# A group's triangular systems begun six steps ahead, inverses stored and loaded in separate steps, Gram stores on two queues

**Trace summary.** One profiled execution on the slowest core, in us unless ns is written; L12 is line 12 of the kernel. 1 busy time (PEld: TensorE's weight loads), 2 busy tenths in 40 slices (PEclk: granted clock), 3 DMA queues, 4 the chain that ended last, 5 costly groups with the idle time before them and its releaser, 6 DMA issues.

```text
span 1157.0 us, 28510 instructions
## 1 busy us (share of the span) xinstructions
PE 999.6 (86%) x11520; PEld 830.4 (72%) x11521; DVE 393.2 (34%) x1391; ACT 229.5 (20%) x625; POOL 143.3 (12%) x214
## 2 busy tenths in 40 slices
PE   4598989998989299999999995338899999999995
PEld 4388888887989178788787874225677777777883
DVE  2756363636321501010111100454453544536000
ACT  2133333323233021212121121000011111111111
POOL 2101010100000011222212221010101111011110
PEclk7759595959576589999999997555899999999998
DMA  7766565644251241111111111030331313314310
GB/s 189 175 149 145 144 151 143 152 124 126 83 153 38 73 130 35 35 35 54 62 35 35 35 35 28 2 131 8 131 123 36 123 49 132 123 29 144 133 39 14
DMA packets 96613, 103.53 MB, mean 89 GB/s; under 512 B 62185, under 2 KB 78711, under 8 KB 96512
## 3 DMA queue, kind: packets, MB, share of 16 engines
q1 hardware_dynamic: 80048, 56.31, 17.3%
q10 hardware_dynamic: 10000, 25.96, 8.4%
q0 software_dynamic: 6464, 19.78, 5.5%
HBM read 81.37 MB, written 21.05 MB: 89 GB/s over the span
## 4 chain that ended last, share of the span: by engine, by line
PE 69%; DVE 11%; DMA 8%; DVEq 4%; issue 3%; SPq 3%; POOL 1%; ACT 0%; POOLq 0%; ACTq 0%
PE M_ps L1176 31%; PE Y_ps L1176 26%; PE T_ps L1241 3%; PE T_ps L1176 3%; DVE outer L637 2%; DMA arena<-inverses 2%; PE Y_ps L1252 2%; DVE lane_inv L642 2%; DVEq L958 2%; SPq L357 2%; DMA inverses<-lane_inv 2%; PE Y_ps L1222 2%; PE T_ps L1348 1%; POOL lane_inv L484 1%; DMA rows_in<-x_rows,gather_now 1%
## 5 line engine op out<-in xcount | busy, mean ns | idle before, releaser
L1176 PE MATMUL M_ps<-xT,arena 128*128 128x128 f32 x2352 | 297.9, 284 | 1.3 <-SPq L415 0.7
L1176 PEld LDWEIGHTS M_ps<-xT,arena 128*128 128x128 f32 x2352 | 283.7, 197 | 14.4 <-SPq L415 1.3
L1176 PE MATMUL Y_ps<-arena,hiddenT 128*128 (+1 forms) x784 | 285.6, 500 | 0.0
L1176 PEld LDWEIGHTS Y_ps<-arena,hiddenT 128*128 128x128 f32 x784 | 139.8, 191 | 70.1 <-issue 0.6
L1123 ACT ACTIVATE hiddenT<-M_ps 128x512 f32<-128x512 f32 x98 | 58.5, 597 | 299.5 <-PE M_ps L1176 299.5
L1176 PEld LDWEIGHTS Y_ps<-chosen_b,reached 128*15 128x15 bf16 x1848 | 50.1, 88 | 47.4 <-DVE reached L726 42.6
L637 DVE SCALAR_TENSOR_TENSOR outer<-lane_inv,lane_scale,lane_gram 128x31 f32<-128x31 f32 (+15 forms) x186 | 74.7, 402 | 21.0 <-POOL lane_scale L479 6.7
L1176 PE MATMUL Y_ps<-chosen_b,reached 128*15 128x8 bf16 x1848 | 57.9, 166 | 25.5 <-DVE reached L726 25.5
L642 DVE TENSOR_TENSOR lane_inv<-lane_inv,outer 128x31 f32<-128x31 f32 (+15 forms) x186 | 63.8, 343 | 14.6 <-issue 0.9
L1176 PE MATMUL M_ps<-k_pad 96*64 96x64 f32 x768 | 40.9, 280 | 30.3 <-DMA k_pad<-k_pad_d 17.5
L1176 PE MATMUL M_ps<-R,arena 64*64 64x48 f32 x768 | 41.5, 262 | 23.7 <-DMA arena<-inverses 23.7
(11 more groups left out here) (201 smaller groups left out, 1039.4 us busy)
## 6 DMA issues: line engine op xcount, KB each, us to landing
arena<-w_d SPq DMA_DIRECT2D x20, 1536.0 KB, 7.4
q_pad<-q_pad_d ACTq DMA_DIRECT2D x22, 384.0 KB, 3.7
k_two<-k_two_d ACTq DMA_DIRECT2D x21, 384.0 KB, 4.2
k_pad<-k_pad_d SPq DMA_DIRECT2D x12, 384.0 KB, 7.4
k_pad<-k_pad_d ACTq DMA_DIRECT2D x12, 384.0 KB, 5.2
x_rows<-x_row SPq DMA_DIRECT2D x24, 192.0 KB, 2.6
v_raw<-v_d ACTq DMA_DIRECT2D x22, 192.0 KB, 2.9
gram<-gram_row SPq DMA_DIRECT2D x96, 32.0 KB, 1.7
```

What stands on the lines that cost most here:

```text
L1176: return nc.tensor.matmul(out, lhsT, rhs, start=start, stop=stop)
```

**Old kernel.**

- median of 3 runs: 1151.85 us (1149.66 to 1152.74)
- profiled execution, its own time: 1158.75 us
- its span: 1157.0 us
- attention part in the span: about 0 to 380 us
- PE busy in the span: 999.6 us (86%)
- DVE, columns of all six groups (L637 and L642): 74.7 and 63.8 us, 186 each
- M_ps matmuls, idle for the load into arena (TT): 23.7 us, 6 times, longest 4.6
- DMA share, 0 to 30, 90 to 120, 150 to 180 us: 0.80, 0.64, 0.65

**Computes.**

```python
B, H, S, D = 4, 8, 768, 48
for t in range(S):
    kt, vt, bt = k_n[:, :, t], v[:, :, t], beta[:, :, t, None]
    y[:, :, t] = einsum('bhd,bhde->bhe', q[:, :, t], state)
    v_old = einsum('bhde,bhd->bhe', state, kt)
    state = state + bt[..., None] * einsum('bhd,bhe->bhde', kt, vt - v_old)
x = y as 3072 rows of 384
x = moe(x, ...)     # 8 experts, the best one for each row
out = moe2(x, ...)  # 8 experts of 384 rows each, assigned in rounds by score
```

**Patch.** The elimination of a group starts one tile earlier on VectorE: pieces for tiles -2 and -1 come before the loop, and it ends with the group's second-to-last tile before its use. `turn_inverses` is split in two, stored in one tile and loaded in the next. Gram products are stored for eleven tiles ahead of the loop, half of the first four tiles' stores and all of the next seven's by ScalarE's queue. In the loop the Gram copy moves behind the state copies, and SyncE stores after `store_x`. Group 0's scaling goes from GpSimd to VectorE. Before the first `new_values`, `keep_busy` is cut in 28 and 12 with a wait for the stored inverses between.

```diff
+        def store_gram(engine, c, sequences):
+            engine.wait_ge(gram_ready, c + 1)
+            for b in sequences:
...
+        def scale_inverses(engine, g):
...
             for c in range(GS):
-                store_gram(c)
+                store_gram(sp, c, range(NB // 2))
             load_lanes(0)
...
-            for c in range(GS, AHEAD - 1):
-                store_gram(c)
-                if c % GS == GS - 1:
-                    load_lanes(c // GS)
+            load_lanes(1)
             sp.wait_ge(TT_cleared, 1)
-            turn_inverses(0)
+            store_inverses(0)
+            load_inverses(0)
             for c in range(TILES):
-                if c % GS == GS - 1 and c + 1 < TILES:
-                    turn_inverses((c + 1) // GS)
-                if c + AHEAD - 1 < TILES:
-                    store_gram(c + AHEAD - 1)
-                if (c + AHEAD) % GS == 0 and c + AHEAD <= TILES:
-                    load_lanes((c + AHEAD) // GS - 1)
+                if c % GS == GS - 2 and c // GS + 1 < GROUPS:
+                    store_inverses(c // GS + 1)
+                if c % GS == GS - 1 and c // GS + 1 < GROUPS:
+                    load_inverses(c // GS + 1)
                 if c > 0:
                     store_x(c - 1)
+                if c + AHEAD < TILES:
+                    store_gram(sp, c + AHEAD, range(NB))
+                    if (c + AHEAD) % GS == GS - 1:
+                        load_lanes((c + AHEAD) // GS)
...
             for g in range(GROUPS):
-                scale_inverses(g)
+                if g > 0:
+                    pool.wait_ge(grown, g + 1)
+                    scale_inverses(nc.gpsimd, g)
...
             def part(c, piece):
-                g, quarter = (c + GS + 1) // GS, (c + 1) % GS
+                g, quarter = (c + GS + 2) // GS, (c + 2) % GS
...
             eliminate(0, CH - 6, CH - 1).then_inc(grown, 1)
+            dve.drain()
+            scale_inverses(nc.vector, 0)
             scale_lanes(1)
...
-            for piece in range(len(SLOTS)):
-                part(-1, piece)
+            for c in (-2, -1):
+                for piece in range(len(SLOTS)):
+                    part(c, piece)
             for c in range(TILES):
...
+                if c % GS == 2 and (c + 6) // GS < GROUPS:
+                    scale_lanes((c + 6) // GS)
                 part(c, 0)
                 part(c, 1)
                 if c > 0:
                     token_logits(c - 1)
-                if c % GS == 2 and (c + 6) // GS < GROUPS:
-                    scale_lanes((c + 6) // GS)
...
             for c in range(GS):
                 copy_gram(c)
+                store_gram(act, c, range(NB // 2, NB))
             root_lanes(0)
-            for c in range(GS, AHEAD - 1):
+            for c in range(GS, AHEAD):
                 copy_gram(c)
+                store_gram(act, c, range(NB))
...
             for c in range(TILES):
-                if c + AHEAD - 1 < TILES:
-                    copy_gram(c + AHEAD - 1)
...
-                if c % GS == 2 and (c + 6) // GS < GROUPS:
-                    root_lanes((c + 6) // GS)
                 if c + 1 < TILES:
...
+                if c + AHEAD < TILES:
+                    copy_gram(c + AHEAD)
...
+                if c % GS == 1 and (c + 7) // GS < GROUPS:
+                    root_lanes((c + 7) // GS)
...
                     pe.wait_ge(nearly_solved, 1)
-                    keep_busy(X_ps[:], 34)
+                    keep_busy(X_ps[:], 28)
+                    pe.wait_ge(inv_out[0], 16)
+                    keep_busy(X_ps[:], 12)
```

More of the change, by code:

```diff
@@ L324, in load_values @@
             engine.dma_start(v_raw[:, c % 2, :, :].rearrange("p h d -> p (h d)"), v_d[c]).then_inc(v_in[c % 2], 16)
+        def store_gram(engine, c, sequences):
+            engine.wait_ge(gram_ready, c + 1)
+            for b in sequences:
+                lanes, own = slice(b * CH, (b + 1) * CH), slice(b % 2 * CH, (b % 2 + 1) * CH)
+                engine.dma_start(gram_d[c].rearrange("h p s -> p h s")[lanes], gram[lanes, c % 3, :, own]).then_inc(
+                    gram_out[c % 3], 16)
+        def scale_inverses(engine, g):
+            inv = lane_inv[:, g % 2, :, :]
+            engine.tensor_tensor(inv, inv, lane_scale[:, g % 2, :].unsqueeze(1).to_broadcast([P, CH, CH]),
+                                 ALU.mult).then_inc(inv_ready, 1)
         def bank(c):
@@ L331, in _ @@
         def _(sp):
[L332 to L337, removed]
             def load_lanes(g):
@@ L346, in load_lanes, with store_inverses @@
                              gram_d[GS * g:GS * g + GS].rearrange("c h (b t) s -> (c h b) (t s)", b=NB)).then_inc(lanes_in[g % 2], 16)
-            def turn_inverses(g):
+            def store_inverses(g):
                 sp.wait_ge(inv_ready, g + 1)
@@ L352, in turn_inverses, with load_inverses @@
                              lane_inv[:, g % 2, :, :].rearrange("p a b -> p (a b)")).then_inc(inv_out[g % 2], 16)
+            def load_inverses(g):
                 sp.wait_ge(inv_out[g % 2], 16 * (g // 2) + 16)
@@ L479, in square_scales @@
                 nc.gpsimd.tensor_tensor(scale, scale, lane_part[:], ALU.mult).then_inc(lane_scale_ready, 1)
[L481 to L485, removed]
             start_inverses(0)
```

**Estimate beforehand.** The prediction took TensorE and its clock to bound the attention part. Gains of about 21, 90 and 2 us, 113 less 22, made some 91 us; it forecast 1061 us, range 1045 to 1098.

**Effect.** The edit saved 5.1% of the run time.

| | before | changed |
|---|---|---|
| median | 1150.95 us (4 runs) | 1093.15 us (4 runs, 1091.33 to 1108.61) |
| ratio | | 0.9492, interval 0.9469 to 0.9514 |
| profiled execution, its own time | 1158.75 us | 1091.33 us |
| its span | 1157.0 us | 1089.5 us |
| last matmul of the attention part ends | 381.67 us | 310.02 us |

The ratio leaves out the run of 1108.61 us, which is counted as a slow one. The gain lies in the attention part, which ends 71.7 us earlier; what follows took 4.2 us longer.

What follows compares the result with a forecast made beforehand.

Steps and rivals of the forecast that it cites:

- The mechanism: Attention part: ending the elimination one tile earlier removes TensorE's waits for inverses, so its clock should stay up.
- The five waits in the loop should go: about 21 us.: Attention loop: scaling, store and load get over a full tile of 9.4 us, removing TensorE's waits, about 21 us.
- 2 tiles times 7.0 us and some 1.5 us of faster idle matmuls for each of six groups, about 90 us.: Attention groups: two tiles each at 9.4 instead of 16.4 us, plus faster idle matmuls; about 90 us gained.
- this wait at 5 us: Tile 1: waits for its R while VectorE does two quarters for group 1 ahead of the loop; 5 us lost.
- perhaps: Tile 1: a fall of the clock might come with the wait for R; no size of its own.
- the clock stays up when there is no long wait: Attention part: with TensorE never idle for long, the clock should stay up; basis of the about 90 us.
- The start gains about 2 us.: Ahead of the attention loop: the changed start was put at a gain of about 2 us.
- The DMA share ... I take 8 us for it.: Attention part: DMA share, already 1.16 in a fast stretch, would be high throughout; 8 us lost.
- The 5 us for VectorE in tiles without Gram products: Tiles without Gram products: VectorE would hold each for about 1 us; 5 us lost in all.
- The sum is 113 less 22: Whole kernel: gains of 113 us less 22 us of costs, some 91 us gained.

Runs made afterwards that it cites:

- the repetition: The changed kernel run once more, unaltered: 1077.97 us median of four runs, ratio 0.9356 (0.9332 to 0.9379).

**Why the prediction was right, and where its sizes were off.**

The prediction was 1061 us with a range of 1045 to 1098; the measured time is 1093.15 us, inside, near the upper end. The mechanism was right. The gain was put at 91 us, and 57.8 us were measured; that this still lay inside is in part luck, for one of eight runs of the changed kernel (1108.61 us) lay outside.

**The cause.** The change is faster because TensorE no longer idles in front of each group's first tile, so its clock doesn't fall there. Before, it idled 3.3 to 4.6 us at tiles 4, 8, 12, 16 and 20, the granted clock went from 1.00 (2.4 GHz) to 0.50 (1.2 GHz), and a tile took 16.4 us instead of 9.3 (14.3 instead of 8.1 without Gram products) until idle matmuls raised it two tiles later. Two kernels show it from both sides. With the elimination and the store of its inverses alone put back one tile later, all else of the change kept, the waits were back (21.7 us in five) and the time was that of before, ratio 1.001 (0.998 to 1.004). And the kernel before with idle matmuls in the same wait, so that nothing arrives earlier, ran at ratio 0.9443 (0.9392 to 0.9494), where the changed kernel ran at 0.9492 in one set of runs and 0.9356 in another. From tile 4's update of the state to tile 8's the kernel before took 58.3 us, this one 44.0 us and the changed one 39.4 us: of the 18.9 us gained in a group, 14.3 are the clock and 4.6 the wait. The Trainium skill, on the page "TensorE: Matmul & The Clock Gate", in the section on the HAM clock gate, says that the throttled state is the default and that activity releases it. The traces agree in part: dense idle matmuls raised the clock each time, but TensorE's ordinary work in tiles 4 and 5 of the kernel before, without a gap from 116.85 to 146.60 us, left it at 0.50.

**"The five waits in the loop should go: about 21 us."** Right; they were 21.0 us in the kernel before. No wait for the inverses is left in the loop; with the elimination put back they were 21.7 us.

**"2 tiles times 7.0 us and some 1.5 us of faster idle matmuls for each of six groups, about 90 us."** This is the term that was mis-sized, in three pieces. From tile 4's update to tile 8's the gain was 18.9 us where the terms with the wait made 19.7, so in a full group it was right. First, the 7.0 us was read from tiles with Gram products; without them a tile gains 6.2 us (14.3 to 8.1), and the idle matmuls gained less too. From tile 16's update to tile 20's the gain was 16.4 us in all (50.9 to 34.5), and some 10 us are missing in the three last groups. Second, the first group gained almost nothing (31.9 to 30.5 us from tile 0's update to tile 2's): VectorE's two quarters of the next elimination ahead of the loop held back `R`, the input of new_values that VectorE makes, for 3.9 us at tile 1, and the clock fell. The prediction had this wait at 5 us and the fall only as "perhaps"; the fall is the larger part, for the stretch took 30.5 us where the full clock with no wait gives 9.3 plus 11.3, 9.9 us less. With idle matmuls in that wait it took 23.9 us. The whole kernel with them (1074.5 to 1076.4 us) was all the same only 1 to 3 us below the changed kernel's three shortest runs. Third, the forecast took it that the clock stays up when there is no long wait. In the first trace it fell at tile 12 behind a pause of 1.0 us, and it took 43.0 us from tile 11's update to tile 14's, where the same kernel in a later trace without the fall took 29.3: 13.7 us.

**"The start gains about 2 us."** Wrong in sign. The inverses of group 0 were scaled at 50.8 us instead of 53.2, so the earlier stores and the scaling on VectorE did give 2.4 us. But the 40 idle matmuls ahead of tile 0 began at the low clock and took 11.22 us, where 34 had taken 7.51 at the full clock, and new_values began at 63.09 us instead of 60.16. Ahead of them the last Gram products and the products behind them now wait for ScalarE's copies four times (13.3 us in all) and run apart; in the kernel before there was one such wait (12.8 us), then work without a gap from 43.70 us on, and the clock rose from 0.50 to 1.00 at 47 us. In return tile 0 ran at the full clock, and then the wait at tile 1 took that back.

**"The DMA share ... I take 8 us for it."** Not needed. Tiles 4 and 5 took 9.3 us at the full clock with shares of 0.52 to 0.82. The 5 us for VectorE in tiles without Gram products were about 1 us (8.9 us once, 8.1 to 8.2 else).

**"The sum is 113 less 22."** The terms named against the gain, 5 us for the wait at tile 1, 5 us for VectorE and 8 us for the DMA share, make 18 and not 22; the other 4 us have no source in the text. The first terms are likewise 2 times 7.0 plus 1.5, six times, which is 93 and was put at 90.

**Behind the loop** the prediction had no term; the untouched part took 779.5 us instead of 775.3, and 777.6 to 782.8 us in five other traces. VectorE waited 101.2 us instead of 93.4 for the counts of the assignment, 77 times. In the five other traces this was 100.5 to 102.8 us, also in the kernel before with idle matmuls, so it is the one trace of the kernel before that stands out, and not the change; the cause stays open.

**The profile and the median.** The sum was made from a profiled execution of 1158.75 us and taken off a median of 1151.85 us. Of the 67.4 us that the two profiled executions differ by, 57.8 are left between the medians.

**The time itself is a draw.** Eight runs of the changed kernel lie at 1075.7 to 1079.5 us (three), 1091.3 to 1093.8 us (four) and 1108.6 us (one). One step is about 16 us, and the fall of the clock at tile 12 cost 13.7 us in the traces. In the second set, of four runs, the median was 1077.97 us, ratio 0.9356 (0.9332 to 0.9379). The two profiles fit the steps: two falls in the loop at 1091.33 us, one at 1075.66 us.

**What to carry to other kernels.**

A wait of 4 us on TensorE can cost four times its length (here 4.6 us of wait and 14.3 us of slow work in a group) when the clock falls behind it and the work that follows doesn't raise it; price a wait by the tiles that run slowly behind it, and look at the granted clock on both sides. Where the data can't come earlier, dense idle matmuls in the wait give most of the same gain in two lines: they leave the wait and take away the fall. Work moved ahead on another engine must be checked against the first tiles as well, where there is nothing to hide it behind.

**What the runs showed of the hardware that was not expected.**

- A pause of only 0.99 us was followed by a fall of the clock, one of 0.72 us at the same instruction was not, one of 0.77 us elsewhere was. A wait of 0.84 us for the inverses at tile 4 (changed kernel with idle matmuls in tile 12) was followed by none, nor was one of 0.96 us for VectorE's logits (kernel before with idle matmuls, tile 16), though there the idle matmuls came right behind. So the length of a short pause alone does not decide; the waits of 2.7 us and more in the loop that no idle matmuls filled were all followed by a fall. The Trainium skill, on the page "TensorE: Matmul & The Clock Gate", in the section on a second HAM failure mode, tells of a kernel whose short idles between groups of matmuls let the clock go up and down. The traces agree in that falls came behind such short pauses.
- The loop's small f32 matmuls kept a full clock up over 200 us in the repetition, with 32 dense idle matmuls among them every 34 to 41 us. The same mix did not raise a low one in 30 us without a gap (kernel before, 116.85 to 146.60 us). Small matmuls can raise it all the same: ahead of the loop of the kernel before, Gram products (f32, 64 columns) in a row from 22.92 us on were followed by a rise from 0.50 to 1.00 between 26 and 27 us, and again at 47 us. In the repetition 7 us of them (21.23 to 28.5 us) raised nothing. What decides stays open.
- TensorE paused behind the same matmul of tile 12 in three traces, for 0.72, 0.99 and 1.56 us, with no wait of the program there, and in the trace with idle matmuls at tile 1 not at all.
